# Routed attention kernel: loading, exponentials and k copy of the first two tiles

## What was changed

Four edits. ScalarE's queue issues the k loads of tiles 0 and 1, ahead of its other work, and SyncE's queue no longer does. On ScalarE the exponentials of unit 0 stand before the copy of tile 1's transposed q, and the copy of tile 1's transposed k is gone. VectorE does that copy, behind `mask(1)`.

```diff
@@ load_qk (SyncE)
                 for src, dst, landed in ((q, q_in, q_ld), (k, k_in, k_ld)):
+
+                    if n < 2 and dst is k_in:
+                        continue
@@ ScalarE
+            for n in range(2):
+                act.dma_start(k_in[:, n, :, :], k[0, :, n * P:(n + 1) * P, :].rearrange("h p d -> p h d"))\
+                   .then_inc(k_ld[n], 16)
             turn_q(0)
             turn_k(0)
             for m in range(LAST):
...
-                if m % 2 == 1 and turns_in(m - 1) is not None:
+                if m % 2 == 1 and m > 1 and turns_in(m - 1) is not None:
                     turn_k(turns_in(m - 1))
...
+                if m == 0:
+                    exps(0)
                 if turns_in(m) is not None:
                     turn_q(turns_in(m))
-                if m < UNITS:
+                if 0 < m < UNITS:
                     exps(m)
@@ VectorE
                     merge(m)
                     mask(m)
+                if m == 1:
+
+                    dve.wait_ge(k_turned, 2)
+                    dve.tensor_copy(k_t[:, 1, :, :], k_bank(1)[:, :].rearrange("p (a m) -> p a m", m=P))\
+                       .then_inc(k_copied, 1)
```

## The computation

```python
scores = scale * np.matmul(q, k.transpose(0, 1, 3, 2))
mask = (rel >= 0) & (rel < window)          # window = 128
scores = np.where(mask, scores + bias[None], -1000000000.0)
scores = scores - np.max(scores, axis=-1, keepdims=True)
attn = np.exp(scores)
attn = attn / (np.sum(attn, axis=-1, keepdims=True) + 1e-09)
x = attn @ v                                # -> (2304, 512)
# soft mixture of experts: logits = x @ phi, 8 experts x 4 slots, relu(slot @ w1) @ w2
# then h = x @ w_in;  out = (h * clip(h + 3, 0, 6) / 6) @ w_out
```

## Baseline

| what | value |
|---|---|
| time, median of 3 (lowest to highest) | 450.49 us (449.58 to 450.64) |
| the profiled execution's own time | 449.22 us |
| its span | 447.5 us |
| TensorE (PE) matmul busy | 418.2 us, 93% |
| VectorE (DVE) busy | 231.1 us, 52% |
| ScalarE (ACT) busy | 212.4 us, 47% |
| GpSimd (POOL) busy | 69.8 us, 16% |
| share of the chain that ended last | PE 85%, DVE 5%, ACT 4%, issue 3%, DMA 1% |

### One profiled run, no edit

The page is one execution under the profiler, slowest core; times in us unless marked ns, Lnnn a source line. Parts: engine busy times, 40 slices in busy tenths (PEclk is TensorE's granted clock), DMA queues, the critical chain, the costliest instruction groups (busy, mean ns, idle before and its releaser), DMA issues.

```text
span 447.5 us, 10212 instructions
## 1 busy us (share of the span) xinstructions
PE 418.2 (93%) x3764; PEld 341.5 (76%) x3764; DVE 231.1 (52%) x697; ACT 212.4 (47%) x601; POOL 69.8 (16%) x112
## 2 busy tenths in 40 slices
PE   5799999999999968888688999999999999999996
PEld 4688788879888854477367888888888888888885
DVE  4358686877677755130163544344444544454442
ACT  2887777777777701000356334333443434343431
POOL 1233133223223302000476100000000000000000
PEclk9999999999999966998899999999999999999999
DMA  9958999797799481999920100001010101010101
GB/s 180 219 147 248 242 246 238 239 259 211 202 239 248 135 310 38 388 386 396 396 97 0 48 1 27 20 3 44 0 47 0 47 0 47 0 47 0 47 2 47
DMA packets 75494, 61.41 MB, mean 137 GB/s; under 512 B 57792, under 2 KB 57792, under 8 KB 75456
## 3 DMA queue, kind: packets, MB, share of 16 engines
q1 hardware_dynamic: 75456, 60.89, 45.1%
HBM read 56.16 MB, written 4.72 MB: 136 GB/s over the span
## 4 chain that ended last, share of the span: by engine, by line
PE 85%; DVE 5%; ACT 4%; issue 3%; DMA 1%; POOL 0%; DVEq 0%
PE probs_turned L980 22%; PE out_turned L980 22%; PE scores L770 7%; PE probs_turned L779 4%; PE scores L923 4%; PE out_turned L795 4%; PE scores L908 4%; PE scores L962 4%; PE routes L826 3%; PE out_turned L799 3%; ACT probs L400 2%; PE turns L810 2%; PE turns L753 2%; PE turns L743 2%; PE routes L850 1%
## 5 line engine op out<-in xcount | busy, mean ns | idle before, releaser
L693 DVE SCALAR_TENSOR_TENSOR g<-u,scores 128x512 f32<-128x512 f32 x72 | 49.6, 688 | 106.7 <-ACT u L438 106.7
L443 ACT ACTIVATE g_hi<-g 128x512 fp32r<-128x512 f32 x72 | 45.5, 632 | 114.6 <-PE out_turned L980 113.8
L400 ACT ACTIVATE probs<-probs,rowmin 128x128 f32<-128x128 f32 (+1 forms) x160 | 62.0, 391 | 3.5 <-DVE rowmin L511 3.5
L980 PE MATMUL probs_turned<-w_out_hi,g_hi 128*128 128x512 f32 x144 | 57.2, 397 | 3.3 <-ACT g_hi L443 3.3
L980 PE MATMUL probs_turned<-w_out_lo,g_hi 128*128 128x512 f32 x144 | 56.9, 395 | 0.0
L980 PE MATMUL probs_turned<-w_out_hi,g_lo 128*128 128x512 f32 x144 | 56.0, 389 | 0.0
L980 PE MATMUL out_turned<-w_out_hi,g_hi 128*128 128x512 f32 x144 | 56.0, 389 | 0.0
L980 PE MATMUL out_turned<-w_out_hi,g_lo 128*128 128x512 f32 x144 | 56.0, 389 | 0.0
L980 PE MATMUL out_turned<-w_out_lo,g_hi 128*128 128x512 f32 x144 | 56.0, 389 | 0.0
L699 DVE TENSOR_TENSOR g_lo<-g,g_hi 128x512 fp32r<-128x512 f32 x72 | 50.8, 706 | 2.8 <-ACT g_hi L443 2.8
L770 PE MATMUL scores<-k_t,q_t 64*128 64x128 f32 (+2 forms) x576 | 42.5, 286 | 0.8 <-ACT k_t L378 0.8
(11 more groups left out here) (133 smaller groups left out, 639.7 us busy)
## 6 DMA issues: line engine op xcount, KB each, us to landing
weight_ring<-in_moe_w_dram SPq DMA_DIRECT2D x32, 1024.0 KB, 7.7
out_dram<-y SPq DMA_DIRECT2D x18, 256.0 KB, 2.0
q_in<-in_q_dram SPq DMA_DIRECT2D x16, 256.0 KB, 4.3
k_in<-in_k_dram SPq DMA_DIRECT2D x16, 256.0 KB, 4.8
v_in<-in_v_dram SPq DMA_DIRECT2D x16, 256.0 KB, 4.0
weight_ring<-in_moe_w_in_dram SPq DMA_DIRECT2D x8, 512.0 KB, 12.4
weight_ring<-in_moe_w_out_dram SPq DMA_DIRECT2D x4, 1024.0 KB, 15.4
q_in<-in_q_dram SPq DMA_DIRECT2D x4, 128.0 KB, 5.5
```

The lines of the kernel that those rows point to most:

```text
L400: act.activation(probs[0:R, m % 2, h, :], probs[0:R, m % 2, h, :], ACT.Exp, bias=rowmin[0:R, m % 2, h:h + 1], scale=-1.0, accum_out=rsum[0 ...
L443: act.activation(g_hi[:, p % 2, :], g_sb[:, p % 4, :], ACT.Copy).then_inc(ghi_ready, 1)
L693: dve.scalar_tensor_tensor(out=g_sb[:, p % 4, :], in0=u_sb[:, p % 2, :], scalar=6.0, in1=bank[p % 4], op0=ALU.min, op1=ALU.mult).then_inc( ...
L980: ins = pe.matmul(bank[4 + kk][:, :], g[:, p % 2, cols], w[:, c, :], start=(p == 0 and i == 0 and a == 0), stop=(p == FPAIRS - 1 and i == ...
```

## A guess before measuring

TensorE was taken as the bound once attention rolls (48.91 of 50 us busy), the first 16 us as a chain between engines. Queue 0, order 1.0 us: 450.49 - 1.0 = 449.5, rounded down to 449.4 us; range 448.0 to 450.7.

## Timing with the edit

About level: a run takes 0.39% less time than it did.

The changed kernel takes 448.14 us (median of 20 runs, 447.31 to 450.25) against 450.45 us (20 runs, 447.77 to 452.87). The ratio is 0.9961, 95% interval 0.9944 to 0.9978. On 450.45 us that is 1.76 us less, by the interval 0.99 to 2.52 us. The profiled execution took 448.81 us with a span of 447.1 us, only 0.4 us less span than the profiled one of before. So one pair of traces doesn't show the whole measured difference, and part of this study is about why.

A forecast was written before the change was run, and what follows sets the result against it.

The forecast's parts named there:

- The scores of unit 2 start 0.9 to 1.0 us earlier: First 16 us: with exponentials from 9.6 us, unit 2's scores start at about 12.6 and not 13.56 us.
- The second queue and the shared DMA engines cancel: 0 us: At the very start: ending TensorE's 0.36 us wait for k is offset by q landing a few tenths later; 0 us.
- The k copy by VectorE: Before unit 2's scores: VectorE ends unit 1's masks near 11.9, copies in some 0.7 us, k there at about 12.6.
- What is won at the start reaches the end whole: From the first 16 us to the end: weight ring, expert stages and last chunks wait on attention's end, so gains stay whole.
- the stage behind attention as fixed: Behind attention: expert stages and last chunks only wait on its end; no change of their own entered the 1.0 us sum.
- the term that I predicted: The whole forecast gain, from the new order on ScalarE at attention's start: 1.0 us off 450.49 us.

## Looking back

### Why the prediction was right in its size, and where it was lucky

The forecast was 449.4 us, range 448.0 to 450.7; measured were 448.14 us and a gain of 1.76 us (0.99 to 2.52) where I had worked out 1.0. I held a gain within 0.3% (1.35 us) for likelier (0.54) than more than that (0.38); the measured centre lies beyond the bound, the interval on both sides of it. Below, "the end of attention" is the moment when SyncE issues the weight loads that wait for the last scores.

**Main cause of the gain: the exponentials of unit 0 no longer wait behind the copy of tile 1's q.** That move alone, without the k loads on ScalarE's queue and without VectorE's copy, took 448.07 us, ratio 0.9950 (0.9934 to 0.9965). ScalarE had waited for TensorE's transposes of tile 1's q until 10.33 us, though unit 0's row minimum was there at 9.60, and TensorE then had nothing to do for 1.36 us. With the order turned and nothing else, that idle time is 0.19 us, unit 2's scores start 1.22 us earlier and attention ends 1.28 us earlier. That this edit carries the gain is shown; how 1.2 to 1.3 us in one trace go with 0.5% (1.6 to 3.0 us) in the times isn't.

**"The scores of unit 2 start 0.9 to 1.0 us earlier": right in kind, a little high.** They started 0.74 us earlier. The 1.22 us of the order lost about 0.2 us to each of the other two parts. VectorE's copy was in my figure: I had k ready at 12.6 us, 5.43 us behind the start of unit 0's scores, and 5.41 us were measured. What I had too small is the cost of the second queue, 0.24 us.

**"The second queue and the shared DMA engines cancel: 0 us": wrong.** k no longer keeps TensorE waiting (0.36 us before), but q lands 0.47 us later and delays both: unit 0's scores start 0.24 us later. Alone the two k loads on ScalarE's queue gave 1.0006 (0.9986 to 1.0026), so no gain. What is issued beside the load that is waited for takes bandwidth from it; with tile 1's q and k on that queue instead of the k of tiles 0 and 1, unit 0's scores came 2.01 us later and the kernel lost its whole gain (450.40 us, 1.0007).

**The k copy by VectorE** entered my sum as if it had to be there. Against a copy by ScalarE it costs 0.20 us: VectorE can copy only behind unit 1's masks, at 12.03, while ScalarE can do it from 11.63, in the shade of TensorE's turn of unit 0's probabilities.

**"What is won at the start reaches the end whole": not so in general.** With the order turned alone it did as far as the end of attention, 1.22 and 1.28 us. In the changed kernel 0.74 us at unit 2's scores was 0.44 us at the end of attention, because in that trace TensorE went on at half speed to about 16.8 us instead of 16. In another execution with the same first stage (the changed kernel with filling behind attention) it reached full speed at 12.9 us and attention ended at 151.96, 0.73 us earlier. Speeding TensorE up without the new order gave nothing there: with five useless transposes in the 1.36 us gap of the kernel before, unit 2's scores took 1.16 instead of 2.08 us, TensorE waited 1.13 us for exponentials, and attention ended 0.10 us earlier.

**The step that failed: I took the stage behind attention as fixed.** It isn't. In the tail behind attention's last scores TensorE's granted clock falls to 0.50, sooner or later. In the nine traces without useless transposes there, the first expert weights started 18.0 to 18.5 us behind attention's end in six traces and 19.3 to 19.5 us in the three others (before among them). In these three the clock fell at 157.4 to 159.5 us, before the tail's first wait of over 1 us and with TensorE still busy; in the six it fell in or just behind one of the first two such waits. What brings the early fall isn't shown, and the choice doesn't follow the shift: the earliest end of attention without any filling (151.36 us, the change without its second queue) had an early fall and 19.53 us, the latest (153.69 us, the queue alone) a late one and 18.04 us. With the k loads back on SyncE the time was nevertheless that of the changed kernel, 448.37 us. The kernel before itself ranged over 5.1 us in 20 runs. This is larger than the term that I predicted, so that the measured 1.76 us and my 1.0 us agree is partly luck.

What stays open: where the part of the 1.76 us beyond the 0.4 to 0.7 us seen at the end of attention comes from. The interval begins at 0.99 us, so some excess is likely. That so much can be gained with hardly any shift is shown: the kernel before with the five useless transposes in its gap ended attention only 0.10 us earlier and yet took 447.08 us (0.9937 against the runs of before beside it), more than the change gained. So a rival for the excess is the clock, and the runs' own granted clocks bear on it: over the whole program 0.9765 in the mean of the changed kernel's 20 runs and 0.9733 in that of 46 runs of the kernel before, made beside the experiments on two chips. As an estimate from these two, the difference over a span of some 448 us is 1.4 us of full-speed time, at most. But with the k loads back on SyncE the gain was the same (0.9959) with a mean clock of 0.9740, that of the runs of before beside it (0.9741); seven runs are too few to exclude the clock there. So the clock is a likely part of the excess, and not shown to be all of it. The changed kernel and the kernel before, both with useless transposes in the tail's waits, differed by 1.94 us in their means over six runs each, which doesn't narrow it. That the fall itself is dear is shown: with transposes of the identity in the tail's waits, the new order alone took 443.32 us (0.9821), the clock at 1.00 behind attention in its trace, against 448.07 us without them. By the two traces 1.68 us of this is there when the first expert weights are used (168.22 against 169.90 us), 3.11 us at the second expert product (184.00 against 187.11), since the clock was still low at the start of the first, and 4.37 us at the first projection (218.81 against 223.18). What gave the last 1.3 us wasn't tried apart.

### What to carry to other kernels

In an engine's in-order program, put the work whose input is already there ahead of a copy whose producer is still busy; look for the pair "idle, waiting for X" and "input of the next item ready earlier" in the timeline. Keep the first load that anything waits for alone on the DMA engines: a second queue shares, it doesn't add. And where a chain of small products with short waits follows a dense stage, watch the granted clock there: useless products in the waits of that chain were worth more here (ratios of 0.980 to 0.986) than the change (0.9961), though they can't prevent a fall that comes before the first of them runs. And compare series of runs rather than two traces: an early or a late fall of the clock alone moved the start of the expert weights by over 1 us against attention's end.

### What the runs showed of the hardware that was not expected

- TensorE ran at half speed for its first work with a granted clock of 1.00 in the windows: 2.08 us for 16 products that take 1.16 us later. The point of change lay between 6.1 and 17.0 us.
- Nine early transposes (1.59 to 3.8 us) didn't move that point when a gap before unit 0's scores stayed open; with four more in that gap it came at about 6.1, 7.3 and 10.2 us in three traces.
- The clock fell to 0.50 for 10 to 17 us behind attention in all nine traces without filling there: in three at 157.4 to 159.5 us, before the first wait of over 1 us, in six in or just behind one of the first two such waits.
- With the waits filled it stayed at 1.00 there in three traces. In two others it fell at 158.4 and 157.6 us, 2.8 and 1.4 us before the first filling transpose ran, and was back after 6.8 us.
- Loads of 256 KB each, issued on a second queue at the same moment as tile 0's q, moved the start of TensorE's work on that q from about 4.2 to 4.7 us.
